# Clustered attention and two MLPs: head sums of the second head kept in rows 0 to 63 and moved by DMA, and a new order on VectorE

### What is the reference?

```python
scores = scale * np.matmul(q, k.transpose(0, 1, 3, 2))
scores = np.where(mask, scores, -1000000000.0)
scores = scores - np.max(scores, axis=-1, keepdims=True)
attn = np.exp(scores)
attn = attn / (np.sum(attn, axis=-1, keepdims=True) + 1e-09)
o = np.matmul(attn, v)
x = o.transpose(0, 2, 1, 3).reshape(B * S, H * D)   # head h fills columns 64h to 64h+63
h = x @ w_in
x = (h * (1.0 / (1.0 + np.exp(-1.702 * h)))) @ w_out
# then a second MLP: softmax-gated hidden layer, layer norm, w_out
```

### What does the change do?

The rows of `v_parts` are laid out alike for both heads: the high part first. The low part's product is always in rows 64 to 127 of `head_out`, and the sum is made in rows 0 to 63. For head 0 it goes to `x_sums` as before; for head 1 it is written into `low_part`, and a DMA on the sync engine's queue carries it from there to rows 64 to 127 of `x_sums`. The copy into `low_part` waits for that DMA before it overwrites the sums, `x_high` waits for it instead of `x_sum`, and `x_high` comes two steps later. On VectorE `x_sum` is now the first after `row_max`, and the first `turned_low` stands between `guarded_sum` and `inverse`.

```diff
-        X_STEPS = [(c * CH + QT + CH - 1 + X_LAG + 1) % STEPS for c in range(2)]
+        X_STEPS = [(c * CH + QT + CH - 1 + X_LAG + 3) % STEPS for c in range(2)]
...
+            def move_sums(it, half):
+
+                sp.wait_ge(x_done, it * 4 + 2 + half + 1)
+                sp.dma_start(x_flat[D:P, bass.ds(x_tokens(it, half * CH), HALF)], low_part[0:D, :]
+                             ).then_inc(x_moved, 16)
+
             def place_turn(it, last=False):
                 load_kq(it, 1)
+                if exists(it, 0, 24, STEPS):
+                    move_sums(it - 2, 0)
                 place_head(it, 0)
                 load_v(it, 0)
+                if exists(it, 0, 24, STEPS):
+                    move_sums(it - 2, 1)
                 if not last:
                     load_kq(it + 1, 0)
                 place_head(it, 1)
...
             gelu_turn(0)
+            for it in range(ITS - 2, ITS):
+                for half in range(2):
+                    move_sums(it, half)
...
             def x_of_low_v(it, n):
                 j, half = n // QT, n // CH
                 act.wait_ge(head_done[j], it * 2 + half % 2 + 1)
-                nc.scalar.copy(low_part[D * j:D * j + D, :],
-                               head_out[D * (1 - j):D * (1 - j) + D, :]).then_inc(x_low_v_done, 1)
+                if half == 3:
+
+                    act.wait_ge(x_moved, (it * 2 + 1) * 16)
+                if half == 0 and not (isinstance(it, int) and it == 0):
+
+                    act.wait_ge(x_moved, it * 32)
+                nc.scalar.copy(low_part[0:D, :], head_out[D:P, :]).then_inc(x_low_v_done, 1)
 
             def x_high(it, half):
 
-                act.wait_ge(x_done, it * 4 + 2 + half + 1)
+                act.wait_ge(x_moved, (it * 2 + half + 1) * 16)
...
             def x_sum(it, n):
                 j, half = n // QT, n // CH
-                rows, at = slice(D * j, D * j + D), bass.ds(x_tokens(it, n), HALF)
+                total = low_part[0:D, :] if j else x_flat[0:D, bass.ds(x_tokens(it, n), HALF)]
                 low_parts_copied = it * 4 + half + 1 if isinstance(it, int) else dve.to_reg(it * 4 + half + 1)
-                nc.vector.tensor_tensor(x_flat[rows, at], head_out[rows, :], low_part[rows, :], ALU.add
+                nc.vector.tensor_tensor(total, head_out[0:D, :], low_part[0:D, :], ALU.add
                                         )._wait_ge(x_low_v_done, low_parts_copied).then_inc(x_done, 1)
...
-                    if pair:
-                        guarded_sum(*lagged(it, n, 2, STEPS))
                     if (exists(it, n, X_LAG, STEPS) and (n - X_LAG) % CH == CH - 1
                             and not (drain and n >= X_LAG)):
                         x_sum(*lagged(it, n, X_LAG, STEPS))
                     if pair:
+                        guarded_sum(*lagged(it, n, 2, STEPS))
+                    if turns:
+                        turned_low(*lagged(it, n, TURN_LAG, STEPS), 0)
+                    if pair:
                         inverse(*lagged(it, n, 2, STEPS))
                     if turns:
-                        turned_low(*lagged(it, n, TURN_LAG, STEPS), 0)
                         turned_low(*lagged(it, n, TURN_LAG, STEPS), 1)
...
-                nc.gpsimd.tensor_scalar(v_parts[j][:, :, j, :], v_raw[j][:], 1.0, 1.0, ALU.mult, ALU.mult
+                nc.gpsimd.tensor_scalar(v_parts[j][:, :, 0, :], v_raw[j][:], 1.0, 1.0, ALU.mult, ALU.mult
...
-                nc.gpsimd.tensor_tensor(v_parts[j][:, :, 1 - j, :], v_raw[j][:], v_parts[j][:, :, j, :].bitcast(F32),
+                nc.gpsimd.tensor_tensor(v_parts[j][:, :, 1, :], v_raw[j][:], v_parts[j][:, :, 0, :].bitcast(F32),
```

More of the change, by code:

```diff
@@ L233, in clustered_attention_two_mlps @@
         x_done = sem("x_done")
+        x_moved = sem("x_moved")
         xh_done = sem("xh_done")
@@ L454, in _ @@
                 sp.wait_ge(mask_stored[x], 16 * B)
-            with sp.Fori(1, ITS - 1) as it:
+            place_turn(1)
+            with sp.Fori(2, ITS - 1) as it:
                 place_turn(it)
```

### What did one profiled run look like?

The page is one execution under the profiler, slowest core; times in us unless marked ns, Lnnn a source line. Parts: engine busy times, 40 slices in busy tenths (PEclk is TensorE's granted clock), DMA queues, the critical chain, the costliest instruction groups (busy, mean ns, idle before and its releaser), DMA issues.

```text
span 636.1 us, 11177 instructions
## 1 busy us (share of the span) xinstructions
PE 623.3 (98%) x3269; PEld 531.0 (83%) x3269; DVE 466.0 (73%) x796; ACT 349.1 (55%) x698; POOL 442.0 (69%) x475
## 2 busy tenths in 40 slices
PE   7899999999999999999999999999999999999998
PEld 4589999999999988888878888788888887888876
DVE  4899999999999965564646766654565688778660
ACT  2899999999999963333335433343332244352341
POOL 3898889889898777666667767666665876857000
PEclk9999999999999999999999999999999999999999
DMA  8846464454553512333332323323330000000001
GB/s 349 290 128 157 109 169 125 113 156 110 151 151 78 199 35 67 99 99 99 99 97 74 100 91 99 102 98 99 99 99 0 1 1 16 34 32 4 34 33 50
DMA packets 23049, 62.75 MB, mean 99 GB/s; under 512 B 3696, under 2 KB 5744, under 8 KB 23024
## 3 DMA queue, kind: packets, MB, share of 16 engines
q1 hardware_dynamic: 21296, 59.30, 30.8%
q10 hardware_dynamic: 1728, 3.15, 1.3%
HBM read 46.51 MB, written 4.72 MB: 81 GB/s over the span
## 4 chain that ended last, share of the span: by engine, by line
PE 74%; DVE 11%; issue 6%; POOL 6%; ACT 1%; DMA 0%; DVEq 0%; POOLq 0%; ACTq 0%
PE banks L605 8%; PE banks L620 7%; PE banks L621 7%; PE banks L622 7%; PE banks L635 6%; PE banks L636 6%; PE banks L637 6%; PE banks L590 6%; DVE probs_tl L1096 3%; PE banks L573 3%; PE banks L577 3%; DVE neg_max L1076 3%; PE banks L758 2%; PE banks L756 2%; PE banks L757 2%
## 5 line engine op out<-in xcount | busy, mean ns | idle before, releaser
L1474 POOL TENSOR_SCALAR probs<-probs,row_inv 128x768 f32<-128x768 f32 x96 | 87.6, 915 | 22.1 <-DVE row_inv L1090 21.2
L1096 DVE TENSOR_TENSOR probs_tl<-banks,probs_th 128x384 fp32r<-128x384 f32 x192 | 97.5, 548 | 6.0 <-ACT probs_th L875 4.9
L875 ACT CAST probs_th<-banks 128x384 fp32r<-128x384 f32 x192 | 82.8, 483 | 18.6 <-PE banks L590 16.4
L1076 DVE TENSOR_REDUCE neg_max<-banks 128x1 f32<-128x768 f32 x96 | 90.6, 945 | 0.2 <-PE banks L577 0.2
L864 ACT ACTIVATE probs<-banks,neg_max 128x768 f32<-128x768 f32 x96 | 88.0, 917 | 1.7 <-DVE neg_max L1076 1.0
L1070 DVE TENSOR_TENSOR gl<-gate,gh 128x512 fp32r<-128x512 f32 x48 | 42.3, 880 | 60.3 <-ACT gh L849 60.3
L590 PE MATMUL banks<-ident,probs 128*128 128x128 f32 x576 | 79.1, 272 | 1.7 <-POOL probs L1474 1.4
L1452 POOL TENSOR_SCALAR downh<-gelu_raw 128x512 fp32r<-128x512 f32 x48 | 31.5, 655 | 70.6 <-PE banks L637 70.6
L1454 POOL TENSOR_TENSOR downl<-gelu_raw,downh 128x512 fp32r<-128x512 f32 x48 | 75.9, 1580 | 4.0
L1444 POOL TENSOR_TENSOR upl<-gelu_raw,uph 128x512 fp32r<-128x512 f32 x48 | 70.4, 1466 | 7.4 <-ACT uph L837 7.1
L635 PE MATMUL banks<-gh,downh 128*128 128x512 f32 x192 | 74.9, 390 | 0.5 <-POOL downl L1454 0.5
(11 more groups left out here) (165 smaller groups left out, 1396.5 us busy)
## 6 DMA issues: line engine op xcount, KB each, us to landing
gelu_raw<-w_gelu SPq DMA_DIRECT2D x48, 512.0 KB, 3.5
pair_t<-lots SPq DMA_DIRECT2D x8, 768.0 KB, 9.7
ln_raw<-w_ln SPq DMA_DIRECT2D x8, 512.0 KB, 4.4
v_raw<-v_r SPq DMA_DIRECT2D x16, 192.0 KB, 2.4
out<-gelu_raw ACTq DMA_DIRECT2D x12, 256.0 KB, 2.0
kq_raw<-k_t SPq DMA_DIRECT2D x14, 192.0 KB, 3.5
kq_raw<-q_t SPq DMA_DIRECT2D x14, 192.0 KB, 3.3
q_parts<-k_high SPq DMA_DIRECT2D x14, 192.0 KB, 2.5
```

Of the source, the lines that this page charges most:

```text
L1076: nc.vector.tensor_reduce(out=neg_max[:, col], in_=score_banks(it, n), op=ALU.max, axis=mybir.AxisListType.XY, negate=True).then_inc(max_d ...
L1096: nc.vector.tensor_tensor(probs_tl[half % 2][at], pt_bank(n, c).rearrange("p (t s) -> p t s", t=CH), probs_th[half % 2][at].bitcast(F32), ...
L1474: nc.gpsimd.tensor_scalar(tile, tile, row_inv[:, n % NP:n % NP + 1], 1.0, ALU.mult, ALU.mult).then_inc(norm_done, 1)
```

### What were the times without the change?

| what | before |
|---|---|
| median of 3 executions | 638.49 us (638.26 to 639.43) |
| profiled execution: its time, its span | 638.12 us, 636.1 us |
| granted TensorE clock over the span | 0.999 of full speed |
| TensorE busy | 623.3 us (98%) |
| VectorE busy | 466.0 us (73%) |
| ScalarE busy | 349.1 us (55%) |
| GpSimd busy | 442.0 us (69%) |
| busy in 60 to 220 us (attention): TensorE, VectorE, ScalarE, GpSimd | 159.48, 157.49, 147.61, 139.60 us of 160 |
| busy in 245 to 636 us (the MLPs): the same | 386.53, 244.75, 143.51, 238.84 us of 391 |

### What happened to the run time?

Change in run time: +0.5%.

The changed kernel takes 642.16 us in the median of 7 executions (640.41 to 643.11), against 638.39 us before (638.11 to 639.43): a ratio of 1.005 with a 95% interval of 1.0041 to 1.0059, so it is slower by 0.5%. The profiled execution took 642.88 us, its span is 640.8 us. The times lie in two groups: three executions whose granted TensorE clock is 1.000 over the span took 640.41 to 640.66 us, four at 0.997 took 642.16 to 643.11 us.

The account below looks back on a forecast made before the run. Attention was taken as bound by TensorE and VectorE, coupled through the head product's single bank. From 638.5 us, 2.5 was taken off for VectorE's order and 0.5 added for transfers: 636.5 us, range 633.3 to 639.6.

Parts of the forecast that it names:

- The cost of the transfer: Attention, each turn's second transfer behind the load of V: 0 to 0.3 us in each of 7 turns, about 0.5 us.
- The tail: End of attention: the last transfer's longer tail is hidden behind weight products that are ready; nothing charged.
- The gain of VectorE's order: Attention, small sum and reciprocal: 32 pairs gain 0.16 us, 5.1 us of VectorE time, about 2.5 us counted.
- The size of the saving: VectorE, small sum and reciprocal with a large subtraction between: a pair costs about 0.14 us instead of 0.30.
- Half of 5.1 us: Attention: about 2.5 us of VectorE's saving counted, since TensorE, ScalarE and VectorE take turns in releasing each other.
- the addition keeps its size: VectorE in attention: the copy, the addition and the V splits keep their sizes, so no gain is counted there.
- the forecast's own gain: Attention: about 2.5 us won from VectorE's closed gaps, before the 0.5 us charged for transfers.
- The coupling: Attention, head product's single bank: TensorE waits 7.9 us in 160 for VectorE's sum, some 10 us over 32 sums.
- The way to slower: Attention: transfer 0.7 us late each turn, 5 us lost against 2.5 won, 641 us; slower by over 0.2%: chance 0.19.

### Why was the prediction wrong?

The forecast was 636.5 us, at most 639.6, and 642.16 us were measured. The main cause of the slowdown is the place of the new transfers and of the split that waits for them at the end of attention, and not their cost in the turns. With the seventh pair's two transfers put ahead of most of the weight loads, and `x_high` back at its old steps after the last turn, the kernel took 637.56 us, against 638.72 us for the kernel before beside it; the changed kernel itself had taken 642.16 us, against 638.39.

- **The cost of the transfer was mis-sized: 0.5 us forecast for all turns, 3.3 us measured in the last turn alone.** The prediction looked at one middle turn, found that the transfer should just fit before ScalarE's next copy, and charged 0 to 0.3 us a turn. That held: the second transfer was issued at 144.07 us, the copy went at 146.33 us and waited 0.20 us. What failed was to take that turn for all of them. In the last turn the queue holds other things: one load of 512 KB for the layer norm had been issued at 208.11 us and four of MLP weights, 512 KB each, from 208.59 us on, the DMA engines moved 390 to 397 GB/s from 210 to 216 us, and the transfer issued at 210.98 us landed 7.13 us later, where the median is 2.3. In the chain of waits:

```profile
210.41 0.55 DVE low_part L1123
...
210.98 7.13 DMA x_sums<-low_part
...
218.18 0.48 ACT low_part L902
```

  The copy waited 2.02 us and TensorE 1.84 us. The Trainium skill ("DMA: Bandwidth & Descriptors", section "Queues, rings and completion order") says that on each DMA engine the descriptors of one issuer's ring are consumed in order; the row of 7.13 us behind these loads agrees. With only one of the four weight loads in front of it the last turn had no such wait and the kernel took 640.43 us.
- **A wait of TensorE can cost more than its length.** After it stood idle for 1.84 us the granted clock was 0.57 for 4 us, and that stretch, from one copy to the next, took 7.90 us; in a run with the same wait and no fall of the clock it took 6.30 us (217.65 to 223.95). The prediction had nothing on this. It happens in a part of the executions: four of seven of the changed kernel had a granted clock of 0.997, 1.5 us and more above the other three. At full clock the loss is 2.2 us (640.57 against 638.39 us); the other 1.6 us of the medians' difference comes with the clock. Not only the first wait brings the fall. With the first wait alone taken away, six of ten executions were still at 0.997; with the second one alone cut from 2.6 to 0.9 us, one of ten; with both places mended, none of eighteen. In the run of the change without VectorE's order the clock stayed full behind a first wait of 1.2 us and fell to 0.69, from 248 to 252 us, behind the second, of 2.6 us.
- **The tail was called hidden, and was not.** The prediction said that the longer tail of the last transfer hides behind weight products that are ready. The last transfer's landing did little: with both places mended ScalarE's split still waits 3.33 us for it, and TensorE does not wait there. But the change also puts `x_high` two steps later, and in the turn after the last the copy of a head product that waits 2.39 us for TensorE, the MLP's second tanh and a cast that waits 0.76 us then come first: the split of the last pair's first half went at 245.34 us and not at 238.62, GpSimd idled 8.90 us before it and split the next weights too late, and TensorE waited 2.56 us. With the split back at its old step alone the wait was 0.9 us, and the time fell from 642.16 to 639.4 us, or from 640.57 to 639.34 us at full clock.
- **The gain of VectorE's order was over-counted.** The size of the saving was right: a pair costs 0.14 us in place of 0.30. Half of 5.1 us was to reach the end; with the order alone a turn is 0.13 us shorter, some 1 us over eight turns, and the kernel took 638.14 us against 638.61, a difference that its interval does not set apart from none. VectorE then waited 7.4 us for ScalarE's high parts and not 4.3.
- **A larger gain was missed.** A sum in rows 64 to 127 is not overlapped with its neighbours on VectorE, and in rows 0 to 63 it is, 0.23 us less for each of 16 sums. Without the new order, the rest of the change makes a turn 0.34 us shorter, which is put down to this overlap by the traces and not by a run of its own. The prediction said that the addition keeps its size, which is true of its 0.55 us and not of the gaps around it; the row at 140.98 us, 0.18 us behind the small sum and 0.59 us ahead of the reciprocal at 141.57, showed both gaps; the first was put down to the order, the second was passed over. The whole change makes a turn 0.31 us shorter, some 2.5 us over eight turns, which is the forecast's own gain. That agreement is luck: the order adds nothing to it, for a turn takes 25.49 us with it and 25.46 us without.
- **The coupling was read rightly.** The prediction took the wait of TensorE's weight loads for the sum as the measure of what a faster VectorE can give back. Over five turns these waits were 6.3 us before, 5.7 us with the order alone (turns 0.65 us shorter in all) and 4.9 us with the sums in the lower rows (1.69 us shorter): what the waits lose, the turns gain, nearly.
- **The way to slower was named, but not its place.** It was given as a transfer late by 0.7 us in each turn; it was late by 0.19 to 0.44 us in five turns and by 2.02 us in one, and without VectorE's new order, where the five small waits were not there, the kernel still took 641.63 us.

The sum by the profiled execution, at the copies: 1.4 us won up to 210 us, 3.3 us lost from there to 226 us (1.9 us by the wait, 1.4 us by the clock), then 2.56 us lost at the last split. That makes 4.5 us, and the spans differ by 4.7 us. The 1.4 us by the clock belong to this execution and those like it.

### What carries over to other kernels?

A transfer that a pipelined loop waits for has to be checked where the loop ends, too: there the queue carries the next stage's loads, and one slot late in the order of a queue or an engine can cost more than the loop gained in all its turns. When something is moved by two steps of a loop, look at what those steps hold in the prologue and the drain. On VectorE, look at the start-to-start distances of an instruction and its neighbours, and not at its duration alone: an operand in other rows can keep it from overlapping.

### What did the runs show of the hardware?

- VectorE: a sum in rows 64 to 127 between instructions on all 128 rows began 0.97 us after a maximum of 0.95 us and its follower 0.60 us after it; in rows 0 to 63 these were 0.87 and 0.47 us.
- DMA: a transfer of 96 KB landed in 2.3 us in the median, and in 7.1 us behind five loads of 512 KB on the same queue.
- TensorE's clock: after one idle stretch of 1.84 us in an otherwise full stage the granted clock fell to the lower level (1.2 GHz) for about 4 us in one execution, and in another kernel's execution a wait of 1.81 us in the same place had no such fall. A wait of 2.56 us in the first of these executions had none behind it, and one of 2.6 us in a third kernel's had (0.69 from 248 to 252 us). With the order alone, which has no new wait, two of ten executions had a granted clock of 0.997 too, where none of 44 of the kernel before had; what made it fall in those is open.
